# Routed experts on TensorE: one piece of code for the three tile counts, in place of three

### Which function is being tuned?

```python
logits = x @ w_gate                       # 1536 x 8
expert_idx = np.argmax(logits, axis=1)    # one expert for each row
# each expert takes at most 384 rows, in the order of the rows
h = np.maximum(np.einsum('ecd,edf->ecf', disp, w1), 0.0)   # 320 -> 1024
y = np.einsum('ecf,efd->ecd', h, w2)                       # 1024 -> 320
out[i] = gate_w[i] * y[expert_idx[i], pos[i]]
```

### What does the change do?

Within `routed`, the up products are written out twice, for 384 and for 256 rows, and the down products once for each tile. The tiles are done in the order 2, 1, 0 in place of 0, 1, 2. An expert with three tiles goes through the 384-row code and tile 2; one with fewer goes through the 256-row code and then makes one transpose into `ps_y[2]`, which only raises `y_psum` for the missing tile. A second `If` then chooses whether tile 1 is made, and all go through tile 0. The first product of tile 0 stands in each branch of that `If`; with one tile only, it raises `y_psum` for tile 1. VectorE's evictions and GpSimd's sends follow the same order 2, 1, 0. One more wait stands ahead of the loop. Each tile now waits for `h_done` slice by slice, not the first one alone.

```diff
+    TILE_ORDER = (2, 1, 0)
...
-                def block_of(tiles):
-
-                    rows = max(tiles, 2) * P
-                    up(e + G1, par, lambda k: xs_hi[par][:, k, 0:rows], lambda k: xs_lo[par][:, k, 0:rows],
-                       ready, rows)
-                    down(e + G1, par, tiles=tiles)
-
+                g = e + G1
+
+                def up_rows(rows):
+                    up(g, par, lambda k: xs_hi[par][:, k, 0:rows], lambda k: xs_lo[par][:, k, 0:rows], ready, rows)
+
+                def start_tile(n):
+                    pe.wait_ge(y_free, 3 * g + TILE_ORDER.index(n) + 1)
+                    pe.wait_ge(h_done, 8 * g + 1)
+                    return pe.matmul(ps_y[n][:, 0:X], h_hi[:, 0, n * P:(n + 1) * P], w2_hi[par][:, 0, :], start=True, stop=False)
+
+                def finish_tile(n):
+
+                    rows = slice(n * P, (n + 1) * P)
+                    for f in range(FT):
+                        pe.wait_ge(h_done, 8 * g + (f + 1))
+                        if f:
+                            pe.matmul(ps_y[n][:, 0:X], h_hi[:, f, rows], w2_hi[par][:, f, :], start=False, stop=False)
+                        pe.matmul(ps_y[n][:, 0:X], h_hi[:, f, rows], w2_lo[par][:, f, :], start=False, stop=False)
+                        mm = pe.matmul(ps_y[n][:, 0:X], h_lo[:, f, rows], w2_hi[par][:, f, :], start=False, stop=(f == FT - 1))
+                    mm.then_inc(y_psum, 1)
 
                 with pe.If_cmp(more, 1, "IS_GT"):
-                    block_of(3)
+                    up_rows(3 * P)
+                    start_tile(2)
+                    finish_tile(2)
                 with pe.Else():
-                    with pe.If_cmp(more, 0, "IS_GT"):
-                        block_of(2)
-                    with pe.Else():
-                        block_of(1)
+                    up_rows(2 * P)
+                    pe.wait_ge(y_free, 3 * g + 1)
+                    pe.transpose(ps_y[2][:, 0:P], h_hi[:, 0, 0:P].bitcast(F32), ident[:]).then_inc(y_psum, 1)
+                with pe.If_cmp(more, 0, "IS_GT"):
+                    start_tile(1)
+                    finish_tile(1)
+                    start_tile(0)
+                with pe.Else():
+                    start_tile(0).then_inc(y_psum, 1)
+                finish_tile(0)
...
+            pe.wait_ge(y_free, 3 * G1 + 3)
...
             def send(e, par):
-                for n in range(NT):
-                    pool.wait_ge(y_free, 3 * e + (3 * G1 + 3 + n + 1))
+                for k, n in enumerate(TILE_ORDER):
+                    pool.wait_ge(y_free, 3 * e + (3 * G1 + 3 + k + 1))
...
-                for n in range(NT):
-                    dve.wait_ge(y_psum, 3 * e + (3 * G1 + n + 1))
+                for k, n in enumerate(TILE_ORDER):
+                    dve.wait_ge(y_psum, 3 * e + (3 * G1 + k + 1))
```

### What does the profiler show before the change?

One profiled execution on the slowest core, in us unless ns is written; L12 is line 12 of the kernel. 1 busy time (PEld: TensorE's weight loads), 2 busy tenths in 40 slices (PEclk: granted clock), 3 DMA queues, 4 the chain that ended last, 5 costly groups with the idle time before them and its releaser, 6 DMA issues.

```text
span 634.1 us, 10634 instructions
## 1 busy us (share of the span) xinstructions
PE 588.4 (93%) x3842; PEld 573.1 (90%) x3842; DVE 285.8 (45%) x607; ACT 215.3 (34%) x468; POOL 212.4 (33%) x238
## 2 busy tenths in 40 slices
PE   0989999999999999999999999999889398899995
PEld 0868889999999999999999999999889398899895
DVE  7268876323332332233223324244425089866362
ACT  5235564212321331133123213214115077646330
POOL 9555539101101110111011011231216157874451
PEclk9999999999999999999999999999979799999999
DMA  6487534941101101110111011120144347774300
GB/s 188 119 207 181 155 152 139 369 190 46 33 12 47 45 3 42 45 47 0 45 45 45 1 47 47 38 81 12 76 141 147 105 136 229 255 231 154 118 15 18
DMA packets 25914, 63.56 MB, mean 100 GB/s; under 512 B 3310, under 2 KB 15543, under 8 KB 25876
## 3 DMA queue, kind: packets, MB, share of 16 engines
q1 hardware_dynamic: 23956, 58.98, 29.3%
q0 software_dynamic: 1920, 4.07, 1.8%
HBM read 52.16 MB, written 13.11 MB: 103 GB/s over the span
## 4 chain that ended last, share of the span: by engine, by line
PE 84%; issue 5%; POOL 3%; DMA 3%; SPq 1%; DVE 1%; ACT 1%; POOLq 0%; DVEq 0%; ACTq 0%
PE bank L507 28%; PE bank L522 12%; PE bank L523 12%; PE bank L524 12%; PE bank L510 5%; PE bank L509 5%; PE bank L445 3%; PE bank L473 2%; DMA g_rows<-g_saved_rows 1%; PE bank L577 1%; PE bank L432 1%; PE bank L636 1%; PE bank L455 1%; PE bank L463 1%; SPq L315 1%
## 5 line engine op out<-in xcount | busy, mean ns | idle before, releaser
L745 ACT ACTIVATE h_hi<-bank 128x384 fp32r<-128x384 f32 x192 | 94.4, 492 | 324.0 <-PE bank L510 323.7
L1161 DVE SCALAR_TENSOR_TENSOR h_lo<-bank,h_hi 128x384 fp32r<-128x384 f32 x192 | 105.5, 556 | 143.4 <-ACT h_hi L745 141.3
L522 PE MATMUL bank<-w_hi_even,h_hi 128*128 128x320 f32 x264 | 81.7, 309 | 0.0
L524 PE MATMUL bank<-w_hi_even,h_lo 128*128 128x320 f32 x264 | 81.6, 309 | 0.0
L523 PE MATMUL bank<-w_lo_even,h_hi 128*128 128x320 f32 x264 | 81.5, 309 | 0.0
L872 POOL TENSOR_TENSOR w_lo_odd<-stage,w_hi_odd 128x512 fp32r<-128x512 f32 x24 | 31.3, 1304 | 149.2 <-DVE w_hi_odd L1126 119.6
L872 POOL TENSOR_TENSOR w_lo_even<-stage,w_hi_even 128x512 fp32r<-128x512 f32 x24 | 31.4, 1308 | 144.2 <-DVE w_hi_even L1126 119.6
L522 PE MATMUL bank<-w_hi_odd,h_hi 128*128 128x320 f32 x248 | 77.4, 312 | 1.4 <-DVE h_lo L1161 1.4
L523 PE MATMUL bank<-w_lo_odd,h_hi 128*128 128x320 f32 x248 | 76.6, 309 | 0.0
L524 PE MATMUL bank<-w_hi_odd,h_lo 128*128 128x320 f32 x248 | 76.6, 309 | 0.0
L507 PE MATMUL bank<-xt_hi,w_hi_odd 128*128 128x384 f32 (+2 forms) x192 | 64.3, 335 | 10.4 <-issue 10.4
(11 more groups left out here) (162 smaller groups left out, 1165.8 us busy)
## 6 DMA issues: line engine op xcount, KB each, us to landing
stage<-w_moe SPq DMA_DIRECT2D x48, 704.0 KB, 4.0
slot_rows<-empty_row SPq DMA_DIRECT2D x1, 4632.0 KB, 20.0
x_slot<-slot_rows SPq DMA_DIRECT2D x24, 193.0 KB, 3.9
qk_rows<-qk_t SPq DMA_DIRECT2D x12, 360.0 KB
kv<-kv_tok SPq DMA_DIRECT2D x12, 324.0 KB
q_diag<-q_t SPq DMA_DIRECT2D x36, 60.0 KB
sig<-o_tok SPq DMA_DIRECT2D x2, 960.0 KB, 6.8
out<-empty_row SPq DMA_DIRECT2D x2, 960.0 KB, 18.6
```

The lines of the kernel that those rows point to most:

```text
L522: pe.matmul(ps_y[n][:, 0:X], h_hi[:, f, rows], w2_hi[w][:, f, :], start=(f == 0), stop=False)
L524: mm = pe.matmul(ps_y[n][:, 0:X], h_lo[:, f, rows], w2_hi[w][:, f, :], start=False, stop=(f == FT - 1))
L745: act.activation(h_hi[:, f, :], ps_h[f % 3][:, 0:BLOCK], ACT.Relu).then_inc(h_hi_done, 1)
L1161: dve.scalar_tensor_tensor(h_lo[:, f, :], ps_h[f % 3][:, 0:BLOCK], 0.0, h_hi[:, f, :].bitcast(F32), ALU.max, ALU.subtract).then_inc(h_done, 1)
```

### What were the times without the change?

| | |
|---|---|
| median of 3 runs | 634.91 us (634.17 to 637.78) |
| span of the profiled execution | 634.1 us |
| TensorE busy in it | 588.4 us, 93% |
| mean granted TensorE clock | 0.982 of full speed |

### What was predicted before the run?

TensorE was taken as the bound, idle while its sequencer jumped to unfetched code. Terms -12.72 - 1.4 - 1.27 + 1.0 + 0.4 = -14.0 us took the median from 634.9 to 620.9 us, bounds 618.4 to 625.2.

### What happened to the run time?

Change in run time: -2.6%.

The changed kernel takes 620.8 us in the median, the kernel before 635.5 beside it: a ratio of 0.974, with an interval of 0.970 to 0.978. In a later series it was 617.0 against 635.6, 0.971 (0.968 to 0.975). The forecast was 620.9. One of the four executions of the changed kernel, 629.1 us, fell in a slower state and is not in the ratio.

A forecast was written before the change was run, and what follows sets the result against it.

The forecast's parts named there:

- Idle times: TensorE's idle times at the starts of experts 1 and 6 and within expert 7 all go: 10.35 + 1.37 + 1.00 = 12.72 us gained.
- Clock: Half clock after the idle time at expert 1's start goes: 15 products at 0.096 us each, 1.4 us gained.
- End: In expert 7, one send instead of two follows the last product, saving 1.27 us.
- Added: Transposes in five experts cost 1.0 us, one more `If` in all eight costs 0.4 us.
- These two waits stay as they are: TensorE's waits for VectorE in experts 2 and 3, 1.9 and 1.4 us, were to stay unchanged.
- One jump still comes too early: Rival: code requested at an edge is needed within 3 to 5 us; costs 1 to 4 us, 622 to 625; chance 0.14.
- The weights take the gain over: Rival: expert 2's last rows or weights are late; 5 to 6 us come back, 626 us; chance 0.07.
- Any first execution costs a fetch: Rival: code executed first costs its fetch however near, expert 1 keeps three long branches; 634 us or little less; chance 0.03.
- each added `If` costs one: Rival: each added `If` forces its own fetch in each expert, 17 us against 14 gained; 638 us; chance 0.04.

### Why was the prediction right?

**The bound and its cause.** The prediction read the 10.35 us idle time as three branches to code that had not come. The runs show it: it stays with the old layout of the code whatever the order of the tiles, goes with three different layouts of short jumps (the change, the old order, 50 dead products), and comes back in part, at other places, with 140 products of code that nobody executes. A loop of 2,217 instructions waits in every round.

**Term by term.** *Idle times*, -12.7 us: they are gone, all three. *Clock*, -1.4: expert 1 took 1.5 us less. *End*, -1.27: measured 1.3, with the order alone 1.3 too. *Added*, +1.4: this was too dear. The transpose with its `If` costs 0.11 us where it can be read, so 0.6 for five, and expert 6, which has both, takes the same 16.0 us as before; so the sequencer's lead hides the branch, as was argued from the 1.0 us in expert 1.

**What was mis-sized.** The step "These two waits stay as they are": experts 2 and 3 take 30.8 us in place of 28.5 in the profile, 2.3 more. 1.1 of it are longer waits for VectorE, 4.4 in place of 3.3. Most of the rest is clock, which the forecast took to be at full speed there: behind the second wait, of 2.3 us, the granted clock falls to 1.2 GHz for 3.4 us (15 products in 532.2 to 535.6). In the other run of the changed kernel the slow stretch came behind the first wait, of 2.1 us, and the two experts took 29.7 us, with waits of 3.2 in all. So it is mostly the slow stretch that returns, and not the longer wait.

It is not shown that this follows from the short jumps. The order of the tiles alone, with the 11.1 us idle time still in place, also has 29.6 us for the two experts, with waits of 3.1; all other variants but the one with 300 dead products have 29.3 to 29.8. The kernel before has the lowest value, and only one profile. Behind waits of about 2 us the clock fell in some profiles and not in others, so the length of the wait does not decide it; what does was not settled, nor why the waits differ by some tenths to a microsecond.

The forecast also had the clock at full speed in expert 0 but for the first 3 us. In the profile it is at half for 5.7 us (468.6 to 474.3), which is the 0.9 us that expert 0 gives back.

So in the routed stage the change is worth 12.8 us in one profile and 14.9 in the other, about the 14.0 forecast. The rest of what was measured is work ahead of the stage: expert 0 starts at 466.9 to 470.6 us in the profiles of all the other kernels, and at 470.9 in the one of the kernel before. The median agreed with the forecast to 0.1 us in one series and was 3.9 us lower in the next, so that agreement is partly luck. The forecast as a ratio, 620.9 to 634.9 or 0.978, lies only at the edge of the first series' interval and outside the second's. By the medians and ratios the gain is rather 15 to 19 us.

**The rivals.** "One jump still comes too early" did not happen in the changed kernel; the kernel with 140 dead products is that case, and its price was 0.6 to 2.5 us a jump, inside the 1 to 4 us that were worked out or a little under. "The weights take the gain over" did not happen: TensorE waits for no transfer of weights or rows in experts 1 to 7, and the 1 to 2 us that experts 2 and 3 lose come with the order of the tiles alone too, where expert 1 starts no sooner. "Any first execution costs a fetch" and "each added `If` costs one" are out.

### What carries over to other kernels?

Where an engine waits for nothing that the profile names, look at its sequencer's branches: a branch of 3 to 5 us is a jump to code that has not been fetched. A piece holds about 256 instructions, two for each product on TensorE, and such branches came here where a skipped variant had about a piece or more: 242 to 436 instructions, waits not counted. With skips of up to 194 none came. Write what variants have in common once, so that each skipped part is well under a piece, and keep a loop with branches below what stays in the store: 1,577 instructions stayed, 2,217 did not. TensorE, idle for 10 us, also paid afterwards, with some 1.4 us of half clock.

### What did the runs show of the hardware that was not expected?

- From 280 to 600 instructions of dead code for each expert the cost rose from 7 to 11 us to 45 to 48 (against 617.0 and 620.8): the great step is where the loop no longer fits.
- Long branches last from 1.0 to 5.3 us. By the count of pieces, those of 1.0 to 1.9 us are jumps whose piece had been asked for a little before; this was worked out, not measured by itself.
- An indirect send costs GpSimd 0.87 us for 16 rows and 0.98 for 128, so leaving rows out saves 0.1 us a send.
- Waits of 1.9 to 2.3 us for TensorE between products were followed by a stretch of half clock in some profiles (behind the first wait in most, the second in one) and by none in others, where the wait was as long: 2.09 us in expert 2 of both runs of the changed kernel, with a granted clock over the expert of 1.00 in one and 0.89 in the other.
